# Attention rounds of a fused kernel: long scores issued a round and a half ahead, short scores first in each round

### What is the reference?

```python
logits = x @ w_gate
# w: softmax over the two best logits of each row
for e in range(E):                       # E = 4
    q, k, v = x @ wq[e], x @ wk[e], x @ wv[e]
    scores = scale * (q @ k.transpose(0, 2, 1))
    scores = np.where(causal, -1e9, scores)
    a = np.exp(scores - scores.max(-1, keepdims=True))
    a /= a.sum(-1, keepdims=True) + 1e-09
    ye = a @ v @ wo[e]
    out += mask_of_e * gate_of_e * ye
...
xn = (x - mu) / np.sqrt(var + 1e-06) * g_ln
return x + np.maximum(xn @ w_ch1, 0.0) @ w_ch2
```

### What does the change do?

TensorE's three score steps 0, 1 and 2 stand between the value products (after the third, fourth and fifth), where two stood before; ScalarE's exponentials of them come after the fourth, fifth and sixth value eviction. In a round TensorE first makes the short scores of the next round (2 rd + 3), then the transposes, then the long scores of the round after (2 rd + 4). ScalarE takes the short exponential before its eviction and the long one after it, where both stood behind it; VectorE takes the short maximum before its eviction and the long one after it, where the long one of the next round stood before and the short one after. Score step 3 goes to the other bank of `mx_ps`. At VectorE the low part of the outputs stays ahead of its eviction, with a short maximum in front of it.

```diff
--- before.py
+++ after.py
@@ -391,7 +391,7 @@
 
             m, last = n // PSTEPS, n // 2 % 2
             if m == 0:
-                return (sc_ps, last, (0, 1)) if n % 2 == 0 else (mx_ps, 0, (1,))
+                return (sc_ps, last, (0, 1)) if n % 2 == 0 else (mx_ps, 0, (0 if n == 3 else 1,))
             if m == 1:
                 return (sc_ps, 0, (0, 1)) if n % 2 == 0 else (sc_ps, 1, (last,))
             return ((sc_ps, 1, (0,)), (sc_ps, 0, (0,)), (sc_ps, 0, (1,)), (sc_ps, 1, (1,)))[n % 4]
@@ -430,7 +430,8 @@
             n = g % BANKS
             return sc_ps[:, n // 2, n % 2, 0:TH] if n < 4 else (ms_ps, yb_ps)[n - 4][:, 0:TH]
 
-        V_BEFORE = 3, 5
+        V_BEFORE = 3, 4, 5
+        V_AFTER = 4, 5, 6
 
         assert KT == 3
 
@@ -938,18 +939,19 @@
                     proj_out(b, g)
                 for tt in range(NC):
                     v_evac(b, tt)
-                    if tt + 1 in V_BEFORE:
-                        exps(b, V_BEFORE.index(tt + 1))
+                    if tt + 1 in V_AFTER:
+                        exps(b, V_AFTER.index(tt + 1))
                 for rd in range(ROUNDS):
                     m, i = divmod(2 * rd, PSTEPS)
                     if m:
                         if i == TURNED:
                             yt_out(b, m - 1)
                         after_pair(b, m - 1, i, IN_ROUNDS)
+                    if rd + 1 < ROUNDS:
+                        exps(b, 2 * rd + 3)
                     p_out(b, rd)
-                    if rd + 1 < ROUNDS:
-                        exps(b, 2 * rd + 2)
-                        exps(b, 2 * rd + 3)
+                    if rd + 2 < ROUNDS:
+                        exps(b, 2 * rd + 4)
                     if rd == GATE_ROUND:
                         act.wait_ge(gate_step, b * GS + 7)
                         nc.scalar.activation(g_exp[:, :, :].rearrange("p t e -> p (t e)"),
@@ -1266,20 +1268,20 @@
             def walk(b, more):
                 for g in range(NPROJ):
                     proj_out(b, g)
-                maxima(b, 0)
-                maxima(b, 1)
+                for n in range(3):
+                    maxima(b, n)
                 for rd in range(ROUNDS):
                     m, i = divmod(2 * rd, PSTEPS)
                     more_rounds = rd + 1 < ROUNDS
                     if more_rounds:
-                        maxima(b, 2 * rd + 2)
+                        maxima(b, 2 * rd + 3)
                     if m:
                         if i == TURNED:
                             yt_out(b, m - 1)
                         after_pair(b, m - 1, i, IN_ROUNDS)
                     p_out(b, rd)
-                    if more_rounds:
-                        maxima(b, 2 * rd + 3)
+                    if rd + 2 < ROUNDS:
+                        maxima(b, 2 * rd + 4)
                     if rd == GATE_ROUND:
                         gate_logits(b)
                     if rd == GATE_ROUND + 1:
@@ -1614,12 +1616,12 @@
                 for rd in range(ROUNDS):
                     m, i = divmod(2 * rd, PSTEPS)
                     if rd + 1 < ROUNDS:
-                        scores(b, 2 * rd + 2)
+                        scores(b, 2 * rd + 3)
                     if m:
                         after_pair(b, m - 1, i, IN_ROUNDS)
                     turned(b, rd)
-                    if rd + 1 < ROUNDS:
-                        scores(b, 2 * rd + 3)
+                    if rd + 2 < ROUNDS:
+                        scores(b, 2 * rd + 4)
                     if i == 0 and m:
                         coefs_turned(b, m - 1)
                         weighted(b, m - 1, 1, range(NB))
```

### What does the profiler show before the change?

The page is one execution under the profiler, slowest core; times in us unless marked ns, Lnnn a source line. Parts: engine busy times, 40 slices in busy tenths (PEclk is TensorE's granted clock), DMA queues, the critical chain, the costliest instruction groups (busy, mean ns, idle before and its releaser), DMA issues.

```text
span 795.4 us, 17722 instructions
## 1 busy us (share of the span) xinstructions
PE 733.4 (92%) x6922; PEld 678.7 (85%) x6922; DVE 441.6 (56%) x1056; ACT 368.0 (46%) x838; POOL 149.1 (19%) x159
## 2 busy tenths in 40 slices
PE   4887888887799999999899999989999999999998
PEld 4766766676788799999779999987899998879998
DVE  5888888886567643136675212667622246764221
ACT  4667767775356532125664112457512235662210
POOL 4567566764101100000011000001100000110000
PEclk9999999999899999999999999999999999999999
DMA  6665857675100010000001000000100000000000
GB/s 168 173 149 115 228 120 184 149 144 112 53 1 1 17 45 21 21 11 11 1 2 60 21 16 7 21 1 1 62 11 11 21 21 1 2 2 1 21 21 21
DMA packets 102193, 40.63 MB, mean 51 GB/s; under 512 B 86000, under 2 KB 101488, under 8 KB 102128
## 3 DMA queue, kind: packets, MB, share of 16 engines
q1 hardware_dynamic: 101856, 38.55, 19.0%
q0 software_dynamic: 272, 1.18, 0.5%
HBM read 30.19 MB, written 9.54 MB: 50 GB/s over the span
## 4 chain that ended last, share of the span: by engine, by line
PE 69%; DVE 11%; ACT 9%; issue 7%; POOL 1%; ACTq 0%; DVEq 0%; DMA 0%; SPq 0%; POOLq 0%
PE sc_ps L1459 20%; PE tp L1581 19%; PE sc_ps L1596 5%; PE tp L1488 4%; PE mx_ps L1502 3%; PE tp L1459 3%; PE mx_ps L1459 3%; DVE grow L1009 3%; DVE suf L991 2%; PE sc_ps L1471 2%; PE mx_ps L1596 2%; ACT pr L878 1%; DVE carry L1046 1%; ACT scrap L772 1%; PE sc_ps L1473 1%
## 5 line engine op out<-in xcount | busy, mean ns | idle before, releaser
L966 ACT ACTIVATE hT_hi<-sc_ps 128x256 fp32r<-128x256 f32 x144 | 54.8, 384 | 192.5 <-PE sc_ps L1459 192.5
L1459 PE MATMUL sc_ps<-aT_hi,w_hi 128*128 128x256 f32 x432 | 123.1, 285 | 0.0
L1459 PE MATMUL sc_ps<-aT_hi,w_lo 128*128 128x256 f32 x432 | 122.2, 283 | 0.0
L1459 PE MATMUL sc_ps<-aT_lo,w_hi 128*128 128x256 f32 x432 | 122.2, 283 | 0.0
L1301 DVE SCALAR_TENSOR_TENSOR hT_lo<-sc_ps,hT_hi 128x256 fp32r<-128x256 f32 x144 | 60.7, 424 | 72.0 <-ACT hT_hi L966 71.4
L1581 PE MATMUL tp<-w_hi,hT_hi 128*128 128x384 f32 x288 | 97.2, 338 | 0.0
L1581 PE MATMUL tp<-w_hi,hT_lo 128*128 128x384 f32 x288 | 96.8, 336 | 0.0
L1581 PE MATMUL tp<-w_lo,hT_hi 128*128 128x384 f32 x288 | 96.7, 336 | 0.0
L757 POOL TENSOR_TENSOR spread<-coef,gate 128x256 f32<-128x256 f32 x24 | 14.2, 612 | 367.0 <-issue 325.6
L1459 PEld LDWEIGHTS sc_ps<-aT_lo,w_hi 128*128 128x128 f32 x432 | 82.3, 190 | 0.0
L1459 PEld LDWEIGHTS sc_ps<-aT_hi,w_lo 128*128 128x128 f32 x432 | 82.3, 190 | 0.0
(11 more groups left out here) (185 smaller groups left out, 1707.9 us busy)
## 6 DMA issues: line engine op xcount, KB each, us to landing
nat_w<-in_w SPq DMA_DIRECT2D x16, 288.0 KB, 3.3
nat_k<-in_k SPq DMA_DIRECT2D x16, 288.0 KB, 3.8
nat_r<-in_r SPq DMA_DIRECT2D x16, 288.0 KB, 4.1
vc<-in_v SPq DMA_DIRECT2D x32, 144.0 KB, 2.9
stage<-in_moe_w_ch SPq DMA_DIRECT2D x6, 768.0 KB, 5.7
x_scratch<-ystage SPq DMA_DIRECT2D x16, 288.0 KB, 4.2
out<-ost SPq DMA_DIRECT2D x24, 192.0 KB, 1.9
xs<-x_scratch SPq DMA_DIRECT2D x3, 1152.0 KB, 5.6
```

The costliest lines, as they stand in the source:

```text
L966: nc.scalar.activation(hT_hi[:, n % FT, :], sc_ps[:, n % 4 // 2, n % 2, 0:TF], ACT.Relu).then_inc(h_hi, 1)
L1459: last = pe.matmul(o, a, c, start=(i == 0), stop=(i == len(ops) - 1), skip_group_check=True)
```

### What were the times without the change?

| | us |
|---|---|
| median of three runs | 798.27 |
| the profiled execution's own time | 796.91 |
| its span | 795.4 |
| TensorE busy over the span | 733.4 (92%) |
| VectorE busy | 441.6 (56%) |
| ScalarE busy | 368.0 (46%) |
| second sequence, 377.5 to 389.0 us (rounds 0 to 3): TensorE, VectorE, ScalarE busy of 11.50 | 9.81, 8.95, 7.16 |
| 389.0 to 402.0 us (rounds 4 to 6): the same, of 13.00 | 12.20, 8.30, 8.45 |
| 402.0 to 416.0 us (rounds 7 to 10): the same, of 14.00 | 13.21, 9.96, 9.25 |

### What was expected?

TensorE was taken to set the pace, its idle 13 us over four sequences being all that reordering can win. 4 x (1.9 - 1.0) = +3.6 us, less some 0.6, on 798.3 gave 801.3 us, range 794 to 807.

### Did it help?

The kernel needs nearly the same time, 0.32% more.

| | before | after |
|---|---|---|
| median, us (21 runs each) | 798.27 (796.5 to 802.65) | 800.76 (799.53 to 805.18) |
| ratio | | 1.0032, 95% interval 1.0018 to 1.0046 |
| profiled execution's own time, us | 796.91 | 805.18 |
| TensorE, VectorE, ScalarE busy, us | 733.4, 441.6, 368.0 | 743.8, 443.9, 367.1 |

The change costs about 2.5 us, forecast were 3.0. The two profiled executions differ by more than the medians, 8.3 us, and 5.9 us of that lie ahead of the changed code: the projections of the first sequence begin at 210.68 us before and at 216.56 us after, with a granted clock of 0.94 and 0.88 of full speed up to there. So what follows compares sequences, not spans.

A forecast was written before the change was run, and what follows sets the result against it.

The forecast's parts named there:

- What the early scores win: First pair: waits of transposes and one long score for exponentials, 2.05 us a sequence at most; about half, 1.0 us, won.
- the gate arithmetic: On VectorE between its maxima in the first pair: one reason given for winning only about half of 2.05 us.
- What the output products cost: Second output product waits for its eviction behind the late long exponential: about 1.9 us a sequence lost over two pairs.
- the third pair: Its output products: narrower steps make TensorE's extra wait about 0.8 us, against over 1 us before.
- hand-overs: Estimated 0.2 us between engines, part of the 2.85 us from the low part's end to the second output product.
- The wait for the low part stays: At the output products, TensorE's wait for the low part of the outputs was to stay at 0.44 us.
- The last rounds: Last rounds: the short exponential comes earlier, taking some 0.6 us off the total.
- The sum: Four sequences of 1.9 us cost less 1.0 us won, +3.6 us, less some 0.6 us: 801.3 us.

### Why the prediction came out right, and where its terms were off

The measured change is 798.27 to 800.76 us (ratio 1.0032, 1.0018 to 1.0046); the forecast was 801.3 us, within 0.5% as the likeliest. **The main cause of the small loss is one place in ScalarE's list: the first output product of each finished pair is evicted behind the long exponential, and this now waits for a maximum that VectorE reaches only after the low part of the outputs and its own eviction. TensorE waits there 6.3 us in eight waits, where it waited 1.0 us before.** With only that eviction moved ahead of the long exponential the wait fell to 2.5 us and the kernel took 798.35 us beside 798.58 us for the kernel before (ratio 0.9976, 0.9950 to 1.0001); the changed sequence got 0.96 us shorter, four times 0.96 being the 3.8 us that left the wait. The mechanism was forecast; that the total came within 0.5 us is in part luck, as the terms below show.

- **What the early scores win.** The prediction said half of 2.05 us a sequence, because the gate arithmetic and ScalarE's eviction would take the rest back. The listed waits in the first pair went from 2.05 us (twice 0.85, once 0.35) to 0.90 us: 0.32 for the last value eviction, which the long score of step 2 covered before it was moved ahead, and 0.58 of a short score for the bank that score steps 5 and 7 share. Another 0.21 us is the long score of step 10, which still waits for the exponential that holds its banks, inside the recorded duration of the transposes ahead of it. That leaves about 0.94 us won. The new order in the first pair alone took 794.83 us against 798.58 us, 0.91 us a sequence. Size right. The waits of 0.32 and 0.58 us are not those that were named. The 0.21 us may be the gate arithmetic's, as the maximum of step 8 stands behind it in VectorE's list; that is read from the order of the rows and was not tested.
- **What the output products cost.** The chain was named link by link, eviction, maximum, exponential, product's eviction, and the trace shows it in that order. Its price was over-sized: 1.9 us a sequence were forecast, 1.33 us measured, 0.97 in the second pair and 0.36 in the third (0.60 us of wait, less the 0.24 us that stood there before). The larger part of the miss is the third pair, put at 0.8 us. In the second pair 2.85 us were forecast between the two products, and 2.59 us measured: VectorE's eviction had begun 0.14 us before the first product, its maximum began 0.47 us after that eviction, recorded with 0.55 us, and the rest is 0.04 us. The 0.2 us for hand-overs had no row behind it; the trace has 0.03 us from the maximum to the exponential and 0.15 us from the product's eviction to TensorE.
- **The wait for the low part stays.** In the second pair it did (0.44 us before, 0.37 after). In the third it grew from 0.35 to 0.62 us, which was not foreseen, and a wait of 0.19 us for another low part (`aT_lo`) is new. Together this is 0.4 us a sequence, which the sum did not have.
- **The last rounds.** The prediction took off 0.6 us, because short exponentials come earlier there. That came about: the first transposes of the third pair waited 0.20 us a sequence for the short exponential before, 0.8 us in all, and this wait is gone. With the old order from the fourth round on it is there again, 0.8 us in four waits.
- **The sum.** Forecast +3.0 us, measured +2.5 us. By sequence: -0.94 (first pair), -0.20 (third pair's first transposes), +1.33 (second products), +0.20 (low part), +0.19 (`aT_lo`) is +0.58 us; the trace has +0.65 us. The other 0.07 us was not settled. One candidate, not tested, is the values, now interrupted three times by scores and not twice; the first matmul after each interruption is recorded with 0.37 us and not 0.28. Over four sequences the output products were put 2.3 us too high, and the two low-part waits, 1.6 us, were left out: these two errors cancel in the main.
- **Not the clock.** The profiled execution after ran its recurrence at a lower granted clock (0.88 against 0.94), and took 5.9 us longer there. But both kernels vary alike: over the whole span the granted clock was 0.953 to 0.983 in 19 runs of the kernel before and 0.964 to 0.980 in 21 runs of the changed one, both with a median of 0.972, and the 0.65 us per sequence lie in a stretch with a granted clock of 1.00.

The Trainium skill, page "PSUM — Partial Sum Buffer", section "Engine vs sequencer instructions", states that the queues of ScalarE and VectorE are strictly first in, first out. The traces agree: with the product's eviction ahead, ScalarE stood idle for 1.21 us up to it, and the long exponential behind it started 0.62 us after its maximum had ended; with the exponential ahead, it started 0.03 us after its maximum had ended, and the eviction behind it started 0.64 us after its product had ended.

### What carries over to other kernels?

When work is issued further ahead, look at every evictor that shares the list of the consumer: an eviction that stood behind a job that was always ready can come to stand behind one that is late, and its buffer then stops the producer. Put first what frees a buffer that is wanted next, and the job with slack behind it. A reorder of this kind is best read as two sums per stage, what its old waits give back and what its new chains cost; here the first was worth 3.6 us when tried alone (four times 0.91), and the second costs 6.2 us (four times 1.56).

### What was not expected of the hardware?

- A chain along one engine was shorter here than the sum of its recorded durations. A VectorE copy of 0.55 us was followed after 0.47 us, a maximum of 0.82 us on VectorE by ScalarE's exponential, another engine, after 0.85 us, and an exponential of 0.80 us, with the reading of its accumulator of 0.19 us, by the next eviction after 0.78 us. So along one engine start-to-start distances, not durations, are to be added; across engines it was the full duration and 0.03 us (VectorE to ScalarE) or 0.15 us (ScalarE to TensorE). The Trainium skill, page "Perfetto Trace Analysis", section "Per-engine timelines", has the recorded window of such an instruction end with the acknowledged write, while the next one may begin to fetch its operands earlier; these overlaps agree with that.
- The recurrence, the same code in all kernels, ended in the five profiled executions between 210.68 and 220.41 us, with granted clocks of 0.94 down to 0.83 over it (0.94 and 0.93 at 210.68 and 211.60 us, 0.87 at 212.07, 0.88 at 216.56, 0.83 at 220.41). A single execution therefore can't weigh a change of 2.5 us here by its span, but its sequences, with a granted clock of 1.00, can.
